# Row product two units behind, sink product in front of the scores, in a windowed attention stage

**Profile.** The page is one execution under the profiler, slowest core; times in us unless marked ns, Lnnn a source line. Parts: engine busy times, 40 slices in busy tenths (PEclk is TensorE's granted clock), DMA queues, the critical chain, the costliest instruction groups (busy, mean ns, idle before and its releaser), DMA issues.

```text
span 1043.2 us, 15623 instructions
## 1 busy us (share of the span) xinstructions
PE 968.1 (93%) x5166; PEld 762.2 (73%) x5166; DVE 412.8 (40%) x1308; ACT 312.0 (30%) x755; POOL 95.5 (9%) x175
## 2 busy tenths in 40 slices
PE   4999999997299999999999966999999999999998
PEld 2666666665188888778888755888888888888887
DVE  5667676766642222342222456321312213123120
ACT  2666666654231111321111334121121211212111
POOL 2111303122200000000000004010010100000000
PEclk9999999999599999999999987999999999999999
DMA  4355545441451111151111104020020200100001
GB/s 99 123 177 167 190 132 193 162 168 42 164 211 41 49 41 40 40 172 64 46 40 40 40 20 121 1 66 16 1 81 0 60 20 0 40 1 11 31 1 40
DMA packets 35987, 76.99 MB, mean 74 GB/s; under 512 B 7520, under 2 KB 9568, under 8 KB 35936
## 3 DMA queue, kind: packets, MB, share of 16 engines
q1 hardware_dynamic: 22048, 49.55, 14.0%
q0 software_dynamic: 6080, 19.93, 6.2%
q10 hardware_dynamic: 7808, 6.87, 2.1%
HBM read 52.74 MB, written 23.59 MB: 73 GB/s over the span
## 4 chain that ended last, share of the span: by engine, by line
PE 90%; DVE 6%; issue 1%; DMA 1%; ACT 1%; POOL 0%; DVEq 0%; ACTq 0%; POOLq 0%
PE bank L619 22%; PE bank L621 22%; PE bank L620 22%; PE bank L482 5%; PE bank L513 4%; PE bank L501 4%; PE bank L494 3%; PE bank L521 3%; PE bank L646 2%; DVE masked L983 1%; PE bank L690 1%; PE bank L614 1%; DVE oT L1023 1%; DMA limits_i<-in_window 1%; DVE w_lo L1256 0%
## 5 line engine op out<-in xcount | busy, mean ns | idle before, releaser
L621 PE MATMUL bank<-yT_hi,m_lo 128*128 128x512 f32 x432 | 168.1, 389 | 0.0
L748 ACT ACTIVATE probs<-masked,row_min 128x264 f32<-128x264 f32 (+1 forms) x192 | 93.4, 487 | 99.9 <-DVE row_min L983 99.9
L619 PE MATMUL bank<-yT_hi,m_hi_b 128*128 128x512 f32 x288 | 112.0, 389 | 0.0
L620 PE MATMUL bank<-yT_lo,m_hi_b 128*128 128x512 f32 x288 | 112.0, 389 | 0.0
L1388 DVE TENSOR_TENSOR b_sb<-bank,a_sb 128x512 f32<-128x512 f32 x36 | 24.9, 691 | 187.8 <-PE bank L621 187.8
L619 PE MATMUL bank<-w_hi,xT_hi 128*128 128x512 f32 x208 | 85.1, 409 | 9.5 <-DVE w_lo L1256 5.0
L621 PEld LDWEIGHTS bank<-yT_hi,m_lo 128*128 128x128 f32 x432 | 81.1, 188 | 16.8
L619 PE MATMUL bank<-w_hi,hT_hi 128*128 128x512 f32 x208 | 83.5, 402 | 5.1 <-DVE w_lo L1256 5.1
L621 PE MATMUL bank<-w_hi,xT_lo 128*128 128x512 f32 x208 | 83.0, 399 | 0.0
L620 PE MATMUL bank<-w_lo,xT_hi 128*128 128x512 f32 x208 | 82.9, 398 | 0.0
L907 ACT ACTIVATE gT_hi<-g_sb 128x512 fp32r<-128x512 f32 x36 | 22.8, 632 | 200.1 <-DVE g_sb L1391 200.1
(11 more groups left out here) (189 smaller groups left out, 1580.2 us busy)
## 6 DMA issues: line engine op xcount, KB each, us to landing
w_sb<-in_moe_w SPq DMA_DIRECT2D x4, 2048.0 KB, 9.7
xr<-x_sorted POOLq DMA_DIRECT2D x28, 256.0 KB, 2.9
y_sorted<-y ACTq DMA_DIRECT2D x26, 256.0 KB, 2.0
kT<-in_k_t SPq DMA_DIRECT2D x16, 400.0 KB, 4.1
qT<-in_q_t SPq DMA_DIRECT2D x16, 384.0 KB, 3.2
v_in<-in_v_p SPq DMA_DIRECT2D x16, 384.0 KB, 3.0
out<-o_sb SPq DMA_DIRECT2D x24, 256.0 KB, 2.0
m_sb<-in_moe_w SPq DMA_DIRECT2D x6, 768.0 KB, 6.0
```

The costliest lines, as they stand in the source:

```text
L619: pe.matmul(psum, a_hi, b_hi, start=first, stop=False)
L620: pe.matmul(psum, a_hi, b_lo, start=False, stop=False)
L621: return pe.matmul(psum, a_lo, b_hi, start=False, stop=last)
L748: last = act.activation(probs[n % 2][:, hd, 0:win_of(t)], masked[n % 2][:, hd, 0:win_of(t)], ACT.Exp, bias=row_min[:, n % 2, hd:hd + 1], s ...
```

**Starting point.**

| what | value |
|---|---|
| median of 3 executions | 1046.09 us (1041.47 to 1046.2) |
| profiled execution, its own time | 1044.78 us |
| profiled execution, its span | 1043.2 us |
| PE busy (matmul), share of the span | 968.1 us, 93% |
| PEld busy (weight load) | 762.2 us, 73% |
| DVE busy | 412.8 us, 40% |
| ACT busy | 312.0 us, 30% |
| mean granted clock of TensorE | 0.974 |
| share of the last-ending chain: PE, DVE | 90%, 6% |

**Task.**

```python
# q, k, v: (4, 8, 768, 64), n_sink 4, window 128
scores = scale * np.matmul(q, k.transpose(0, 1, 3, 2))
keep = is_sink | in_window
scores = np.where(keep, scores, -1000000000.0)
a = np.exp(scores - np.max(scores, axis=-1, keepdims=True))
a = a / (np.sum(a, axis=-1, keepdims=True) + 1e-09)
x = np.matmul(a, v)                     # -> (3072, 512) rows
logits = x @ w_gate + modality_bias[modality_id]
# argmax expert e of each row, its softmax value as gate:
out[mask] = gate_w[mask, None] * (np.maximum(x[mask] @ w1[e], 0.0) @ w2[e])
# second layer
h = np.maximum(np.maximum(x @ w1, x @ w2), x @ w3)
return h @ w_out
```

**Modification.** There are two oT buffers. The row product, and VectorE's scaling of its result, run two units behind. The sink product comes before the scores and opens the accumulation in bank 6, with a wait on the copy of unit n-1 in front of it; the last value product closes the accumulation. The routing steps of the last batch, interleaved on VectorE, move by one unit; behind the last unit two row products are left instead of one.

```diff
-        oT = sb(one, "oT", [P, P])
+        oT = [sb(one, f"oT{i}", [P, P]) for i in range(2)]
...
-                pe.matmul(bank[5][:, 0:PW], oT[:, :], to_rows[:, n // QT % PPB, :], start=True, stop=True
+                pe.matmul(bank[5][:, 0:PW], oT[n % 2][:, :], to_rows[:, n // QT % PPB, :], start=True, stop=True
                           ).then_inc(rows_ready, 1)
+
+            def sinks(n):
+
+                if n:
+                    pe.wait_ge(oT_kept, n)
+                g, t = divmod(n, QT)
+                if t == 0:
+                    pe.wait_ge(v_loaded[g % 2], 32 * (g // 2) + 32)
+                if t >= 2:
+                    pe.wait_ge(sinks_spread, sinks_until(n) + 1)
+                    pe.matmul(bank[6][:, 0:P], v_sink[g % 2][:, :],
+                              sink_cols[n % 2][:, :, :].rearrange("p a c -> p (a c)"), start=True, stop=False,
+                              skip_group_check=True)
 
             def values(n):
                 g, t = divmod(n, QT)
                 tiles = key_tiles(t)
-                if t == 0:
-                    pe.wait_ge(v_loaded[g % 2], 32 * (g // 2) + 32)
...
-                                       pT[n % 2][:, col:col + P], start=w == 0, stop=t < 2 and w == len(tiles) - 1,
+                                       pT[n % 2][:, col:col + P], start=t < 2 and w == 0, stop=w == len(tiles) - 1,
...
-                if t >= 2:
-                    pe.wait_ge(sinks_spread, sinks_until(n) + 1)
-                    mm = pe.matmul(bank[6][:, 0:P], v_sink[g % 2][:, :],
-                                   sink_cols[n % 2][:, :, :].rearrange("p a c -> p (a c)"), start=False, stop=True,
-                                   skip_group_check=True)
                 mm.then_inc(values_done, 1)
...
-                        pe.wait_ge(rows_kept, n)
+                        pe.wait_ge(rows_kept, n - 1)
...
-                    if n:
-                        to_row(n - 1)
+                    if n >= 2:
+                        to_row(n - 2)
+                    sinks(n)
                     if n + 3 < NUNITS:
                         scores(n + 3)
                     values(n)
+                to_row(NUNITS - 2)
                 to_row(NUNITS - 1)
...
-                    if b and c == 3:
+                    if b and c == 4:
                         route(b - 1)
...
-                if n:
-                    keep_rows(n - 1)
+                if n >= 2:
+                    keep_rows(n - 2)
...
                 dve.wait_ge(values_done, n + 1)
-                dve.tensor_copy(oT[:, :], bank[6][:, 0:P]).then_inc(oT_kept, 1)
+                dve.tensor_copy(oT[n % 2][:, :], bank[6][:, 0:P]).then_inc(oT_kept, 1)
...
-                    if b and c < 8:
-                        route(b - 1, c)
+                    if b and 1 <= c < 9:
+                        route(b - 1, c - 1)
+                keep_rows(NUNITS - 2)
                 keep_rows(NUNITS - 1)
```

More of the change, by code:

```diff
@@ L587, in wide_unit @@
                 pe.wait_ge(rows_kept, n + 1)
-                pe.matmul(bank[5][:, 0:PW], oT[:, :], to_rows[:, bass.ds(hp, 1), :].rearrange("p a c -> p (a c)"),
+                pe.matmul(bank[5][:, 0:PW], oT[0][:, :], to_rows[:, bass.ds(hp, 1), :].rearrange("p a c -> p (a c)"),
                           start=True, stop=True).then_inc(rows_ready, 1)
@@ L1160, in wide_unit @@
                 wide(dve.reciprocal(wide_inv[:, :], wide_eps[:, :]))
-                wide(dve.tensor_copy(oT[:, :], bank[6][:, 0:P]))
+                wide(dve.tensor_copy(oT[0][:, :], bank[6][:, 0:P]))
                 dve.sem_inc(oT_kept, 1)
```

**After the run.** Run time went down by 2.5%.

| | before | after |
|---|---|---|
| median | 1045.07 us (4 executions, 1041.47 to 1046.2) | 1017.33 us (4 executions, 1017.2 to 1020.66) |
| ratio after/before | | 0.9745, 95% interval 0.9717 to 0.9773 |
| profiled execution's own time / span | 1044.78 / 1043.2 us | 1017.2 / 1015.6 us |
| PE busy, mean granted clock | 968.1 us, 0.974 | 945.2 us, 0.975 |

The kernel is 27.7 us faster. Lines behind the change have moved: the row product is still L501, the sink product is L513 (L521 before), the value products L524 (L513 before), masking L991 (L983), the copy to oT L1031 (L1023).

A forecast was written before the change was run, and what follows sets the result against it. TensorE was taken to set the attention stage's pace, stalled by the oT copy: 96 units times 0.22 to 0.26 us, 21 to 25, less 0.4 for the end and 1 for routing; minus 22 from 1046 gives 1024 us, 1017 to 1035.

The forecast's parts named there:

- a TensorE busy for 38.89 of 40 us hides a stall: Attention stage: TensorE sets the pace, yet its row product waits for VectorE's oT copy, idle 24.5 us before 186 loads.
- The stall per unit, 0.22 to 0.26 us, 21 to 25 us in all: Before each row product's load in attention: wait for the oT copy, removable in 96 units, all on the chain.
- One us taken off for the routing steps on VectorE: Attention stage: where routing steps fill VectorE, a little of the gain may leak, 1 us.
- The longer end of the stage, 0.4 us lost: End of the attention stage: one row product comes behind another, about 0.4 us more.
- the copy would get a whole unit of slack: VectorE's copy to oT: out 0.3 us after the last value product plus 0.29, covered by transposes (0.43) and row product (0.24).
- the order keeps the number of switches between full-array and half-array products: TensorE's order in attention: switches between full and half-array products stay the same in number, no matmul added or removed.
- The strongest way to the other side: Attention: copy queues behind two 0.43 us masking operations, sink product waits instead; 1047 us; same 0.08, slower 0.04.

**Why the prediction was right, and where its sizes were off.**

The main cause of the 27.7 us is that TensorE no longer waits, in each of 96 units, for VectorE's copy of the value products that it has just finished. The idle time in front of the row product's weight load fell from 24.5 to 1.5 us, and with the row product two units behind alone (and the second oT buffer that this needs) the kernel took 1019.31 us, against 1017.33 for the whole change and 1044.51 for the kernel before beside it. The prediction named this wait and its release, and put the time at 1024 us, in a range of 1017 to 1035; it came to 1017.33, at the lower edge.

- That a TensorE busy for 38.89 of 40 us hides a stall: right. When a second copy was put in front of the release, adding 0.2 us per unit, the kernel before became 17.8 us slower; a TensorE limited by its own work wouldn't have felt it.
- The stall per unit, 0.22 to 0.26 us, 21 to 25 us in all: too small. This is the term that was mis-sized. Its low end was read from one unit, with a sink product and four transposes, and taken for all 96; its high end is the 24.5 us of idle time, which the sum didn't go by: it used 23. For that kind of unit the low end was right: the spacing from transposes to row product fell from 0.66 to 0.44 us with the row product two units behind and the sink product left in its place. But in the same kernel it fell by 0.39 us behind a pair's first tile, whose value products are half as many so that VectorE is still masking when they end (0.78 to 0.39), by 0.18 behind the second, and by 0.43 where only two transposes stand to hide the copy (0.65 to 0.22). Three units of six are of these other kinds. A pair came from 14.44 to 12.80 us, 0.27 us per unit and 26 in 96. With the whole change it is 12.75, and from the first to the last value products the stage took 26.3 us less.
- One us taken off for the routing steps on VectorE: right in direction, 0.4 to 0.5 us in size. The three pairs of heads in which routing starts won 0.3 us each, since its reduction of 0.84 us no longer delays TensorE. The three that follow lost 0.4, 0.4 and 0.6 us against a plain pair (0.79 us above one before, 1.19 to 1.39 after), at least half of it in front of the sink product, where the wait for the copy now stands.
- The longer end of the stage, 0.4 us lost: not seen at that size. The last row product loads 1.62 us behind the last value products, 1.46 before, and from the last value products to the first expert product it took 29.12 us before and 29.10 after.
- The remaining part of the difference isn't shown to be the change's: in the profiled execution of before TensorE's granted clock was 0.66 of full speed for 5 us late in the experts' stage, 1.00 in the changed kernel at the same place, worth 1.7 us by estimate. Executions of the kernel before differ among themselves by 4.7 us (1041.47 to 1046.2), and the interval of the ratio, 0.9717 to 0.9773, stands for 24 to 30 us.
- That the copy would get a whole unit of slack: wrong, and it cost some 2 us. The prediction had it start when the value products end. It starts when VectorE has masked the next scores, 0.82 us after the value products' first load, with no idle time before it, and ends 0.11 us before the sink product loads. Where only two transposes stand ahead, the sink product waits for it, 0.14 us in each pair of heads; 1.9 us of idle time stand in front of its loads in the stage. With a second copy the changed kernel took 1029.38 us, 12 more (10 by the traces); with the sink product left at the end of the unit and the same second copy it took 1018.72 us, nothing more than without that copy (1019.31).
- That the order keeps the number of switches between full-array and half-array products: right, and it matters. With the row product behind the scores, one unit behind, the wait for the copy vanishes too, but with one switch more per unit the kernel took 1036.96 us, 17.7 more than with the row product two units behind alone.
- The strongest way to the other side, in which the copy queues behind the masking and the sink product takes over the wait: part of it came true. The copy does queue there, and the sink product is the next to feel it: not in units with four transposes, where the copy ends 0.11 us ahead of it, but in the one of six with two, at 0.14 us and not at the size of the old wait.

The sink product in front is worth little. Alone it took 1037.68 us, 6.8 less than before, since the copy's release comes earlier but VectorE is still masking. On top of the two-unit distance it shows no gain that the runs can tell from none: the medians are 1019.31 without it and 1017.33 with it, with overlapping intervals, and the attention stage, from the first to the last value products, took 206.73 us without it and 207.07 with it. It saves 0.05 us per unit with a sink product and gives that back in the waits for the copy, since it spends the slack that the distance brings. Whether a different order on VectorE would win still more wasn't tried.

**What to carry to other kernels.**

Where an engine's own product comes back to it through another engine, look at the idle time of the weight loads in front of the consumer, not at the matmuls' busy share, and count how much work stands between producer and consumer in every kind of unit, above all in the one that has least of it: priced by one kind, the gain came out at 22 us, and 26 were won. A second buffer and a distance of one more unit took nearly the whole wait here (1.7 us of idle time left of 24.5) for no added work; moving the producer earlier took a quarter, because the engine between had something else in its queue. When reordering, count the passages between full and partial array: one more per unit cost 0.2 us.

**What the runs showed of the hardware.**

- A passage between products over the full array and products with 64 rows or 64 columns costs about 0.2 us: one more of them in each of 96 units made 17.7 us (1036.96 against 1019.31). Behind the row product the next load comes after 0.24 us when it is for the full array and 0.44 when it is for 64 rows or 64 columns. From 64 rows it takes as long to 64 columns as to the full array (0.64 and 0.65 us).
- The four transposes take 0.44 us to the next full-array load when a full-array product runs ahead of them, and 0.39 when value products on 64 columns do; in the latter case the load of the transposes had stood idle for 0.17 us before ("issue" in the rows). So the order with the sink product in front saves 0.05 us per unit with a sink product, 0.2 per pair of heads, of which the wait of 0.14 us in the unit with two transposes takes back most.
- The granted clock fell to 0.66 over 5 us in one execution and stayed at 1.00 in another, though TensorE had done the same work ahead of it, a wait of 2.56 us for the weights' lower part included. No run here shows what decides it.
